# Attention stage without GpSimd: segments joined by a doubling scan between TensorE transposes

## The chip, the core and the metric

The kernel runs on one core of one Trainium2 chip. The metric is the device time of an execution in microseconds. Five engines work side by side, each through its own queue of instructions in program order: TensorE (PE, its weight loads PEld), VectorE (DVE), ScalarE (ACT), GpSimd (POOL) and SyncE (SP), which issues most DMAs. They are ordered among each other by semaphores alone.

## What is computed

Three layers follow one another: a gated linear attention, a dense layer with a rational activation, and a layer with one expert per token. The change is in the attention. There are 4 batches of 8 heads, 768 steps and 48 channels, all in float32:

```python
mag = np.sqrt(a_re * a_re + a_im * a_im)
scale = np.minimum(mag, 0.999) / (mag + 1e-06)
a_re_n, a_im_n = (a_re * scale, a_im * scale)
...
for t in range(S):
    ...
    new_re = ar * S_re - ai * S_im
    new_im = ar * S_im + ai * S_re
    kv = np.einsum('bhd,bhe->bhde', k[:, :, t], v[:, :, t])
    S_re, S_im = (new_re + kv, new_im)
    y[:, :, t] = np.einsum('bhd,bhde->bhe', q[:, :, t], S_re)
```

The gates a are complex and are normalised to a magnitude of at most 0.999. Instead of stepping through time, the kernel forms the running product r of the gates from step 0 to t, multiplies q by r and k by the inverse of r, and is left with a causal linear attention in chunks of 128 steps, which are matrix products.

## The kernel before

**Layout.** For the gates a batch lies on 128 partitions: 8 heads times 16 segments of J = 48 steps. A partition holds its 48 steps by 48 channels, 2304 elements, for each quantity. A segment is cut into G = 6 blocks of JB = 8 steps. `unit` has three planes for each of two batches in turn: u1 and u2 are the real and imaginary part of the gate, u0 is a work plane and then minus u2.

**Stages of a batch.** `squares` on ScalarE and `magnitude` on VectorE form the squared magnitude; `rsqrt` on ScalarE (Ln, Exp, Square) a first inverse root, and on VectorE a Newton step (L717, L718). `scale` makes the factor from it with the limit 0.999 and the 1e-06 (two passes with one input, L724 and L725, and one with two), and `make_gates` multiplies a with it. `minus` writes -u2. `scan` runs seven steps inside all blocks at once: L377 and L378 multiply, L379 adds. VectorE scans four blocks of a segment and GpSimd (`scan_last`) the other two. `join_blocks` chains the six block ends into `prefix`, in five iterations of `times` (L361 to L364, four small passes). The segment ends then have to be chained over the 16 segments of a head, which lie on different partitions: SP writes them to DRAM (`gather_ends`) and reads them back with a head per partition, `join_segments` runs 14 iterations of `times` on 8 partitions (VectorE for the first two batches, GpSimd for the others), and `spread_carries` takes the result through DRAM into `seg_carry`. `carry_in` multiplies it into the block prefixes, and six passes over the whole batch multiply the prefixes into the gates: products with the real part on VectorE (`apply_carry`, L737, L741), those with the imaginary part on GpSimd (L558, L560), then a difference and a sum (L743, L744). `norm_squares`, `norm`, `norm_inverse` form 1/|r|^2; `make_k` (L756 to L761) writes the k side of `tilde` on VectorE, and `make_q` (L567) the q side on GpSimd, 4608 elements each.

**Matrix part.** TensorE transposes `tilde` in 24 groups of four (L912), first the k side, into four PSUM banks; `copy_transposes` (L634 on ScalarE, L775 on VectorE) takes them to `kT` and `qT`, one group in two on either engine after batch 0. Then six chunks of 128 steps follow: `scores` (L862) and a transposed k (L871, copied by `copy_ktok`), `mask` on VectorE (L767, two halves), `outputs` (L885, L886) and the state (L893), and `copy_outputs` on ScalarE, which also issues the stores of x (L655).

**Order.** Every engine's list is written out by hand in its `step`, where batch i's matrix part stands beside the gates of batches i+1 and i+2: VectorE has the Newton step, gates, carry and scan between the masks of the chunks, and ends its step with `make_k` and its share of the copies. TensorE starts the transposes of a batch after the last outputs of the one before. In the last batch's step `round` on ScalarE and `split` on VectorE also prepare the weights of the next layer in seven pieces (L108, L113), which SP loads once the buffers of q and k are free. All buffers of the stage share one arena: t0 to t3 lie in `tilde`, so `carry_in` of a batch waits for the transposes of the one before.

Of the kernel before, what the change touches and what calls it, by code (L numbers as in the profile page):

```python
# [5 lines left out]
ALU = mybir.AluOpType  # L6
# [5 lines left out]
MAG_MAX = 0.999  # L12
RANGE = 2.0 ** -16
# [4 lines left out]
def _constants(nc, ctx):  # L18
# [8 lines left out]
    q_one = sb("q_one", [P, 1])  # L27
    in_range = sb("in_range", [P, 48])
# [4 lines left out]
    with nc.Block() as block:  # L33

        @block.gpsimd
        def _(pool):
            nc.gpsimd.memset(eps[:, :], EPS)
            nc.gpsimd.memset(q_one[:, :], 1.0 + EPS)
            nc.gpsimd.memset(in_range[:, :], 1.0)
# [8 lines left out]
    return dict(ident=ident, causal=causal, eps=eps, q_one=q_one,  # L48
# [141 lines left out]
def _attention_phase(nc, q, k, v, a_re, a_im, x_cols, arena, consts, weights):  # L190

# [15 lines left out]
    ends_dram = nc.dram_tensor("segment_ends", [P, C2], f32).ap()  # L215
    carry_dram = nc.dram_tensor("segment_carries", [P, C2], f32).ap()

    with ExitStack() as ctx:
# [9 lines left out]

        unit = arena("unit", 0, [2, J, 3, D])

# [8 lines left out]
        probs = arena("probs", VT + NC * HD, [2, H, P])  # L241
# [6 lines left out]
        def ends_of(par):  # L248


            spare = unit[:, par, :, 0, :]
            return (spare[0:H, 0:2 * SEG, :].rearrange("h (s c) d -> h s c d", c=2),
                    spare[:, 2 * SEG:2 * SEG + 2, :], spare[:, 2 * SEG + 2:2 * SEG + 4, :])

        def blocks(t):
# [6 lines left out]

        xout = sb("xout", [ODD + D, 2, HH, P])

# [3 lines left out]
        one = sb("one", [H, 2, D])  # L268
        seg_carry = sb("seg_carry", [P, 2, D])
# [7 lines left out]
        pG = pb("pG", [P, 512])  # L277

        a_loaded = sem("a_loaded")
# [5 lines left out]
        rsqrt_ready = sem("rsqrt_ready")  # L285
        unit_ready = sem("unit_ready")
        minus_ready = sem("minus_ready")
        scan_done = sem("scan_done")
        last_scan_done = sem("last_scan_done")
        one_ready = sem("one_ready")  # L290
        one_stored = sem("one_stored")
        prefix_ready = sem("prefix_ready")
        carry_made = sem("carry_made")
        ends_stored = sem("ends_stored")
        ends_loaded = sem("ends_loaded")
        carry_stored = sem("carry_stored")
        carry_loaded = sem("carry_loaded")
        block_carry_ready = sem("block_carry_ready")
        cross_ready = sem("cross_ready")
# [4 lines left out]
        norm_used = sem("norm_used")  # L304
# [16 lines left out]
        pool_step = sem("pool_step")  # L321
        join_step = sem("join_step")
# [4 lines left out]
        early = {s: sem(f"early_{n}") for n, s in dict(squares_ready=squares_ready, sum_ready=sum_ready,  # L327
                                                       rsqrt_ready=rsqrt_ready, unit_ready=unit_ready).items()}

        def span(half):  # L330
            return slice(0, J) if half is None else slice(half * J // 2, (half + 1) * J // 2)

        def done(s, half):
            return early[s] if half == 0 else s

        def gate_parts(par, half=None):
            return (unit[:, par, span(half), n, :] for n in range(3))
# [4 lines left out]

# [12 lines left out]

        def times(T, chain, dst, before, own, pre_a, pre_b):

            def part(c):
                return before[:, c, :].unsqueeze(1).broadcast_to([before.shape[0], 2, D])
            n = before.shape[0]  # L360
            T.tensor_tensor(pre_a[0:n], part(0), own, ALU.mult)  # L361
            chain.link(T.tensor_tensor(pre_b[0:n], part(1), own, ALU.mult))
            T.tensor_tensor(dst[:, 0, :], pre_a[0:n, 0, :], pre_b[0:n, 1, :], ALU.subtract)
            return T.tensor_tensor(dst[:, 1, :], pre_a[0:n, 1, :], pre_b[0:n, 0, :], ALU.add)  # L364


        GV = G - 2

        def scan(eng, T, chain, b, par, g0, g1, done):

            U = unit[:, par, :, :, :].rearrange("p (g j) c d -> p g j c d", j=JB)[:, g0:g1]
            scan_a, scan_b = (t[:, g0:g1] for t in scan_temporaries(par))
            eng.wait_ge(minus_ready, b + 1)
            for j in range(1, JB):
                def part(c):
                    return U[:, :, j - 1, 1 + c, :].unsqueeze(2).broadcast_to([P, g1 - g0, 2, D])
                T.tensor_tensor(scan_a, part(0), U[:, :, j, 1:3, :], ALU.mult)  # L377
                chain.link(T.tensor_tensor(scan_b, part(1), U[:, :, j, 0:2, :], ALU.mult))  # L378
                last = T.tensor_tensor(U[:, :, j, 1:3, :], scan_a, scan_b, ALU.add)  # L379
                if j < JB - 1:  # L380
                    chain.link(last)
            last.then_inc(done, 1)

        def join_segments(eng, T, chain, b, par):

            ends, pre_a, pre_b = ends_of(par)
            eng.wait_ge(ends_loaded, (b + 1) * 16)
            for s in range(1, SEG - 1):
                last = times(T, chain, ends[:, s, :, :], ends[:, s - 1, :, :], ends[:, s, :, :], pre_a, pre_b)
                if s < SEG - 2:  # L390
                    chain.link(last)
            last.then_inc(carry_made, 1)

        ACT_GROUPS = [g for g in range(2 * NG) if g % 2 == 0]
        DVE_GROUPS = [g for g in range(2 * NG) if g not in ACT_GROUPS]

        def copiers(b):
# [1779 lines left out]
```

## Time and profile before

| | us |
|---|---|
| median of 3 runs | 1135.67 (1135.06 to 1135.74) |
| the profiled execution | 1132.66 |
| its span, first to last instruction | 1130.7 |
| its busy time: PE / DVE / ACT / POOL | 757.4 / 853.8 / 568.8 / 710.2 |
| attention stage, to its last matmul | about 516 |

Busy time counts an instruction from its start to its end by the profiler, whether it computes or waits inside. The lists of waits count the idle time of an engine ahead of an instruction and name what ended it. A timeline row has the start in microseconds from the start of the span, the duration, the engine, the line, the operation with what it writes and reads, how many instructions were merged (x2), and in brackets the idle time before it. Two passes on VectorE without a wait between them overlap by a little in these rows, so steps are taken from start to start.

### The profile page before, as it was taken

The numbers are of one execution on the slowest core, as the hardware profiler recorded it, in microseconds if no ns is written. First come the engines' busy times: TensorE is split into PE (matmuls) and PEld (weight loads), VectorE is DVE, ScalarE is ACT, GpSimd is POOL, SyncE is SP. The second block draws the span as 40 slices with busy tenths as digits, with TensorE's granted clock in tenths as the row PEclk, the third lists the DMA queues.
The fourth block names the chain that finished last, engine by engine and source line by source line (L and its number), as shares of the span: only waits on it lengthen the run. The fifth ranks groups of instructions, "written<-read, shape, count | busy, mean of one in ns | idle before, by whom it ended". The sixth has DMA issues, their size and how long they took to land. (4 is left out here: it accounts for less than half of the span.)

```text
span 1130.7 us, 13937 instructions
## 1 busy us (share of the span) xinstructions
PE 757.4 (67%) x4370; PEld 644.3 (57%) x4371; DVE 853.8 (76%) x1110; ACT 568.8 (50%) x810; POOL 710.2 (63%) x676
## 2 busy tenths in 40 slices
PE   0000068545743583493999899899899998943996
PEld 0000058434743573493788788788787787732886
DVE  4868968987778756862887887987888879734873
ACT  4121293234432423362776576676685666622772
POOL 0623682989798970301887587696696686821663
PEclk9999995657856796697999999999999999955998
DMA  6200202222002212242000010010000000047690
GB/s 209 84 7 0 83 3 100 101 43 100 19 14 57 88 33 56 112 135 74 4 2 28 1 57 1 1 57 1 29 28 0 29 1 1 28 160 285 230 333 26
DMA packets 65874, 74.03 MB, mean 65 GB/s; under 512 B 33744, under 2 KB 57808, under 8 KB 63376
## 3 DMA queue, kind: packets, MB, share of 16 engines
q1 hardware_dynamic: 53520, 67.67, 17.9%
q10 hardware_dynamic: 9984, 4.72, 1.7%
q0 software_dynamic: 2304, 0.81, 0.3%
q8 instruction: 34, 0.56, 0.2%
q14 instruction: 32, 0.26, 0.1%
HBM read 61.77 MB, written 17.75 MB: 70 GB/s over the span
## 5 line engine op out<-in xcount | busy, mean ns | idle before, releaser
L912 PE MATMUL pT<-ident,tilde 128*96 128x128 f32 x192 | 31.8, 316 | 206.3 <-DVE tilde L761 200.0
L912 PEld LDWEIGHTS pT<-ident,tilde 128*96 128x96 f32 x192 | 24.3, 146 | 211.0 <-issue 141.7
L1337 POOL TENSOR_TENSOR g_lo<-g,g_hi 128x512 fp32r<-128x512 f32 x96 | 124.2, 1294 | 20.7 <-ACT g_hi L1411 20.3
L1612 PE MATMUL pH<-xT_hi,w_in_hi 128*128 128x512 f32 x288 | 120.0, 417 | 17.6 <-DVE xT_lo L1567 15.9
L1329 POOL TENSOR_TENSOR habs<-lin,habs 128x512 f32<-128x512 f32 x96 | 124.3, 1295 | 8.0
L1326 POOL TENSOR_SCALAR lin<-habs,coef 128x512 f32<-128x512 f32 x96 | 75.5, 786 | 84.2 <-ACT habs L1393 83.2
L1613 PE MATMUL pH<-xT_lo,w_in_hi 128*128 128x512 f32 x288 | 118.0, 410 | 0.0
L1614 PE MATMUL pH<-xT_hi,w_in_lo 128*128 128x512 f32 x288 | 117.7, 409 | 0.0
L1625 PE MATMUL pY<-g_hi,w_out_hi 128*128 128x512 f32 x288 | 115.7, 402 | 1.8 <-POOL g_lo L1337 1.6
L1627 PE MATMUL pY<-g_lo,w_out_hi 128*128 128x512 f32 x288 | 114.7, 398 | 0.0
L1626 PE MATMUL pY<-g_hi,w_out_lo 128*128 128x512 f32 x288 | 114.2, 397 | 0.0
L1393 ACT ACTIVATE habs<-pH 128x512 f32<-128x512 f32 x96 | 57.7, 601 | 107.7 <-PE pH L1614 107.6
L862 PE MATMUL pS<-qT,kT 96*128 96x128 f32 x384 | 69.3, 341 | 61.6 <-DVE probs L767 54.9
L1483 DVE TENSOR_TENSOR g<-g,pH 128x512 f32<-128x512 f32 x96 | 65.8, 686 | 57.5 <-ACT g L1394 57.0
L862 PEld LDWEIGHTS pS<-qT,kT 96*128 96x128 f32 x384 | 62.0, 247 | 63.7 <-DVE probs L767 56.1
L567 POOL TENSOR_TENSOR tilde<-qin,unit 128x4608 f32<-128x4608 f32 x4 | 44.6, 11162 | 60.1 <-DVE t L757 60.1
L1394 ACT ACTIVATE g<-pH,coef 128x512 f32<-128x512 f32 x96 | 74.4, 775 | 0.0
L1484 DVE SCALAR_TENSOR_TENSOR g<-g,coef,pH 128x512 f32<-128x512 f32 x96 | 71.8, 748 | 3.4
L1493 DVE SCALAR_TENSOR_TENSOR g<-g,coef,pR 128x512 f32<-128x512 f32 x96 | 71.8, 748 | 3.4
L1612 PEld LDWEIGHTS pH<-xT_hi,w_in_hi 128*128 128x128 f32 x288 | 56.5, 196 | 31.0 <-issue 16.0
L1403 ACT ACTIVATE pR<-habs,q_one 128x512 f32<-128x512 f32 x96 | 66.7, 695 | 9.9 <-POOL habs L1329 9.6
L174 POOL TENSOR_TENSOR expert_lo<-expert_raw,expert_hi (+1 forms) x16 | 43.4, 2732 | 43.7 <-ACT expert_hi L166 33.1
(225 smaller groups left out, 2268.1 us busy)
## 6 DMA issues: line engine op xcount, KB each, us to landing
expert_raw<-in_moe_w_dram SPq DMA_DIRECT2D x16, 1536.0 KB, 8.1
are<-in_a_re_dram SPq DMA_DIRECT2D x4, 1152.0 KB, 5.2
aim<-in_a_im_dram SPq DMA_DIRECT2D x4, 1152.0 KB, 7.6
qin<-in_q_dram SPq DMA_DIRECT2D x4, 1152.0 KB, 5.3
vt<-in_v_dram SPq DMA_DIRECT2D x24, 192.0 KB, 3.9
kin<-in_k_dram SPq DMA_DIRECT2D x4, 1152.0 KB, 7.5
x_cols<-xout ACTq DMA_DIRECT2D x48, 96.0 KB, 2.1
out_dram<-rows SPq DMA_DIRECT2D x6, 768.0 KB, 3.5
```

What stands on the lines that cost most here:

```text
L862: last = T.matmul(pS[hh][:, i * P:(i + 1) * P], kTf[:, cols], qTf[:, cols], start=True, stop=True)
L1326: nc.gpsimd.tensor_scalar(lin[:, t, :], habs[:, t, :], coef[:, 5:6], coef[:, 4:5], ALU.mult, ALU.add).then_inc(lin_ready, 1)
L1329: nc.gpsimd.tensor_tensor(quad[:, t, :], lin[:, t, :], habs[:, t, :], ALU.mult).then_inc(quad_ready, 1)
L1337: nc.gpsimd.tensor_tensor(g_lo[:, f % RG, :], g[:, f % RG, :], g_hi[:, f % RG, :].bitcast(f32), ALU.subtract).then_inc(g_split, 1)
L1394: nc.scalar.activation(g[:, f % RG, :], pH[f % 2][:, :], ACT.Identity, scale=coef[:, 3:4], bias=coef[:, 2:3]).then_inc(poly_ready, 1)
L1484: V.scalar_tensor_tensor(p, p, coef[:, 1:2], pH[f % 2][:, :], ALU.add, ALU.mult).then_inc(h_used, 1)
L1612: T.matmul(pH[f % 2][:, :], w_in_hi[:, k, fs], xT_hi[:, par, k, :], start=(k == 0), stop=False)
L1613: T.matmul(pH[f % 2][:, :], w_in_hi[:, k, fs], xT_lo[:, par, k, :], start=False, stop=False)
L1614: last = T.matmul(pH[f % 2][:, :], w_in_lo[:, k, fs], xT_hi[:, par, k, :], start=False, stop=(k == KD - 1))
L1625: T.matmul(pY[d][:, :], w_out_hi[:, f, ds], g_hi[:, f % RG, :], start=(f == 0), stop=False)
L1626: T.matmul(pY[d][:, :], w_out_lo[:, f, ds], g_hi[:, f % RG, :], start=False, stop=False)
L1627: last = T.matmul(pY[d][:, :], w_out_hi[:, f, ds], g_lo[:, f % RG, :], start=False, stop=(f == NF - 1))
```

## The change

GpSimd keeps two memsets of the stage; all its passes go to VectorE, whose `scan` now covers all six blocks. The transfers through DRAM go. In their place TensorE transposes the 128 segment ends to 48 partitions (`turn_ends`), VectorE joins all 16 segments of all heads there in four rounds in which the reach doubles (1, 2, 4, 8), and TensorE transposes the result back (`turn_carries`); `carry_in` reads it from PSUM. The gates take three passes of `scalar_tensor_tensor` after the Newton step, and the factor with 1e-06 is made by ScalarE (`shrink`). TensorE transposes the q side first, since `make_q` now stands ahead of `norm` and `make_k`. ScalarE copies all groups, in three parts with `shrink` and `minus` of the next batch between them; only in the last batch does VectorE copy half of the k side. The scan of batch i+1 stands ahead of the first mask of batch i, and gates are made one batch ahead. SP loads a of batch 0 in halves and k of batch 0 ahead of v. The weights' splits of the last batch stand one mask earlier.

```diff
...
+            def shrink(b, half=None):
+                u0, u1, u2 = gate_parts(b, half)
+                act.wait_ge(slope_ready, nth(b, half))
+                nc.scalar.activation(u0, u1, ACT.Identity, scale=-EPS, bias=consts["one"][:, 0:1]).then_inc(shrink_ready, 1)
...
+                copy_transposes(i, range(0, NG - 3))
+                if follow:
+                    shrink(i + 1)
+                copy_transposes(i, range(NG - 3, NG + 4))
+                if follow:
+                    minus(i + 1)
+                copy_transposes(i, range(NG + 4, 2 * NG))
                 copy_ktok(i, 0)
-                if scan_follows:
-                    rsqrt(i + 2, par)
                 for c in range(NC):
                     if c < NC - 2:
                         copy_ktok(i, c + 1)
-                    if follow and c == NC - 1:
+                    if follow and c == NC - 2:
                         norm_inverse(i + 1)
+                    if look and c == NC - 1:
+                        rsqrt(i + 2)
                     copy_outputs(i, c)
...
+            def gates(b, half=None):
+                u0, u1, u2 = gate_parts(b, half)
+                part = part_of(half)
+                dve.wait_ge(shrink_ready, nth(b, half))
+                chain.link(V.scalar_tensor_tensor(u1, u2, MAG_RANGE, u0, ALU.min, ALU.mult))
+                V.scalar_tensor_tensor(u2, aim[:, part, :], MAG_MAX, u1, ALU.mult, ALU.mult).then_inc(im_ready, 1)
+                V.scalar_tensor_tensor(u1, are[:, part, :], MAG_MAX, u1, ALU.mult, ALU.mult).then_inc(unit_ready, 1)
...
+            def join_segments(b):
+                X = chain_of_ends
+                pre_a, pre_b = join_temporaries(b % 2)
+                dve.wait_ge(ends_turned, b + 1)
...
+                chain.link(V.tensor_copy(X[:, :, :, 1:SEG], ends_bank[:, :, :, 0:SEG - 1]))
+                reach = 1
+                while reach < SEG:
+                    n = SEG - 1 - reach
...
+                    own = X[:, :, :, 1 + reach:SEG]
+                    V.tensor_tensor(pre_a[:, :, :, 0:n], part(0), own, ALU.mult)
+                    chain.link(V.tensor_tensor(pre_b[:, :, :, 0:n], part(1), own, ALU.mult))
+                    V.tensor_tensor(own[:, 0], pre_a[:, 0, :, 0:n], pre_b[:, 1, :, 0:n], ALU.subtract)
+                    last = V.tensor_tensor(own[:, 1], pre_a[:, 1, :, 0:n], pre_b[:, 0, :, 0:n], ALU.add)
+                    reach *= 2
...
+            def step(i):
+                chain.restart()
+                b = i + 1
+                slope(b)
+                newton(b)
+                gates(b)
+                scan(b)
+                mask(i, 0)
+                join_blocks(b)
+                mask(i, 1)
+                join_segments(b)
+                carry_in(b)
+                apply_re(b)
+                mask(i, 2)
+                apply_im(b)
+                mask(i, 3)
+                make_q(b)
+                mask(i, 4)
+                norm(b)
+                if b + 1 < B:
+                    magnitude(b + 1)
                 mask(i, 5)
...
+                make_k(b)
+
+            def last_step(i):
+                copy_transposes(i)
+                for c in range(NC):
+                    mask(i, c)
+                    for n in W_PIECES[c - 1] if c else ():
+                        weights["split"](dve, n)
...
+            def turn_ends(b):
+                pe.wait_ge(ends_ready, b + 1)
+                for c in range(2):
+                    last = T.transpose(pT[0][0:D, c * P:(c + 1) * P], prefix[:, G - 1, c, :], ident[:, :])
+                last.then_inc(ends_turned, 1)
...
+            def step(i):
+                follow = i + 1 < B
+                transposes(i)
+                scores(i, 0)
+                scores(i, 1)
+                if follow:
+                    turn_ends(i + 1)
+                pe.wait_ge(v_loaded, (i + 1) * 16 * NC)
+                outputs(i, 0)
+                if follow:
+                    turn_carries(i + 1)
...
```

What moves on VectorE, first at the end of one batch's step and the start of the next. Before, `make_k` (L757 to L761) is followed by VectorE's share of the copies, and the next batch's masks come before its gates:

```order
L760 TENSOR_TENSOR kin<-t_87,kin 128x2304
L761 TENSOR_TENSOR tilde<-kin,unit 128x4608
L775 COPY kT<-pT 96x4x128
L775 COPY kT<-pS 96x4x128
...
L775 COPY qT<-pS 96x4x128
L348 ISA
L711 SCALAR_TENSOR_TENSOR unit<-unit 128x48x48
L767 TENSOR_TENSOR probs<-pS,causal 128x512 x4
L717 SCALAR_TENSOR_TENSOR unit<-unit 128x48x48
L718 SCALAR_TENSOR_TENSOR unit<-unit 128x48x48
```

In the change (`make_k` is L652 to L656, `mask` L662) the gates and the whole scan (L570 to L572, seven times) follow at once:

```order
L655 TENSOR_TENSOR kin<-t_89,kin 128x2304
L656 TENSOR_TENSOR tilde<-kin,unit 128x4608
L339 ISA
L539 SCALAR_TENSOR_TENSOR unit<-unit 128x48x48
L544 SCALAR_TENSOR_TENSOR unit<-unit 128x48x48
L550 SCALAR_TENSOR_TENSOR unit<-unit 128x48x48
L551 SCALAR_TENSOR_TENSOR unit<-aim,unit 128x48x48
L552 SCALAR_TENSOR_TENSOR unit<-are,unit 128x48x48
L570 TENSOR_TENSOR unit<-unit 128x12x48
...
L662 TENSOR_TENSOR probs<-pS,causal 128x512 x2
```

The copies are gone from VectorE there, and between one `make_k` and the next nothing of VectorE's is left on another engine but `shrink` and `minus`.

On ScalarE, the same place in the change, from `copy_outputs` of the last chunk (L465) and `rsqrt` (L422 to L424) on; before, the first copy of a group (L634) came right behind the last stores (L655), and `rsqrt` inside the next step:

```order
L422 ACTIVATE unit<-unit 128x48x48
L423 ACTIVATE unit<-unit 128x48x48
L424 ACTIVATE unit<-unit 128x48x48
L465 ACTIVATE xout<-pY 112x512
L473 DMA x_cols<-xout 48x4x128 x2
L339 ISA
L454 COPY qT<-pT 96x4x128 x2
L454 COPY qT<-pS 96x4x128 x2
...
L454 COPY qT<-pT 96x4x128
L429 ACTIVATE unit<-unit,one 128x48x48
```

`shrink` (L429) has nine copies ahead of it, and those have `rsqrt` of the batch after and the last outputs ahead of them.

## Rows read from the trace of the kernel before

**Rows 1.** windows by stage: length, busy PE PEld DVE ACT POOL (instructions), clock, DMA share, GB/s.

```profile
0.00:141.50 141.50, 0.02 (x1) 0.07 (x3) 107.06 (x115) 35.72 (x24) 54.52 (x64) 1.00 0.23 77
141.50:265.40 123.90, 71.01 (x488) 62.33 (x488) 105.85 (x128) 51.97 (x55) 91.67 (x91) 0.67 0.20 59
265.40:375.60 110.20, 58.73 (x488) 54.17 (x488) 85.75 (x63) 42.00 (x43) 98.57 (x107) 0.70 0.17 45
375.60:467.90 92.30, 49.54 (x488) 46.04 (x488) 61.63 (x35) 30.43 (x37) 51.15 (x65) 0.76 0.20 54
```

**Rows 2.** list of waits: engine, line, releaser; us in total, times, longest.

```profile
PE pT L912 <- DVE tilde L761: 200.0, 4, 141.5
POOL t L549 <- DMA seg_carry<-segment_carries: 53.7, 4, 24.7
DVE probs L767 <- PE pS L862: 30.7, 25, 4.0
```

**Rows 3.** timeline of GpSimd and VectorE, `tilde` and prefix passes.

```profile
124.25 12.27 POOL L567 TENSOR_TENSOR tilde<-qin,unit 128x4608 f32<-128x4608 f32 x1 [30.46 <-DVE t L757]
...
126.80 14.53 DVE L761 TENSOR_TENSOR tilde<-kin,unit 128x4608 f32<-128x4608 f32 x1
...
260.43 4.96 DVE L761 TENSOR_TENSOR tilde<-kin,unit 128x4608 f32<-128x4608 f32 x1
...
315.60 2.56 DVE L737 TENSOR_TENSOR t<-unit,prefix 128x2304 f32<-128x2304 f32 x1 [1.53 <-POOL prefix L553]
318.07 7.44 DVE L741 TENSOR_TENSOR t<-unit,prefix 128x2304 f32<-128x2304 f32 x1
```

**Rows 4.** timeline of VectorE: last scan steps of a batch and a mask.

```profile
352.25 0.56 DVE L379 TENSOR_TENSOR unit<-unit 128x384 f32<-128x384 f32 x1
...
353.90 0.56 DVE L379 TENSOR_TENSOR unit<-unit 128x384 f32<-128x384 f32 x1
354.38 1.28 DVE L767 TENSOR_TENSOR probs<-pS,causal 128x512 f32<-128x512 f32 x2
```

**Rows 5.** timeline of VectorE: one iteration of `join_segments` to the next.

```profile
69.43 0.25 DVE L361 TENSOR_TENSOR unit<-unit 8x96 f32<-8x96 f32 x1
...
70.23 0.24 DVE L361 TENSOR_TENSOR unit<-unit 8x96 f32<-8x96 f32 x1
```

**Rows 6.** timelines of ScalarE and VectorE: first pass, and first scan pass.

```profile
10.52 1.16 ACT L602 ACTIVATE unit<-are 128x1152 f32<-128x1152 f32 x1 [6.67 <-DMA aim<-in_a_im_dram]
...
35.99 0.56 DVE L377 TENSOR_TENSOR unit<-unit 128x384 f32<-128x384 f32 x1 [1.23 <-ACT unit L616]
```

**Rows 7.** timeline of ScalarE: a full pass and the copies of groups.

```profile
65.41 2.12 ACT L611 ACTIVATE unit<-unit 128x2304 f32<-128x2304 f32 x1
...
142.57 1.95 ACT L634 COPY kT<-pT 96x512 f32<-96x512 f32 x2 [21.31 <-PE pT L912]
144.31 2.01 ACT L634 COPY kT<-pS 96x512 f32<-96x512 f32 x2
```

**Rows 8.** timelines of PE and ScalarE, and a window: chunks of scores.

```profile
296.99 1.12 PE L862 MATMUL pS<-qT,kT 96*128 96x128 f32 x8
...
303.16 0.83 ACTq L655 DMA_DIRECT2D x_cols<-xout  x2
...
313.53 2.07 PE L862 MATMUL pS<-qT,kT 96*128 96x128 f32 x8 [4.45 <-DVE probs L767]
...
323.92 0.82 ACTq L655 DMA_DIRECT2D x_cols<-xout  x2
...
313.50:322.30 8.80, 8.77 (x57) 8.02 (x57) 7.27 (x3) 4.09 (x7) 8.66 (x5) 0.50 0.10 24
```

**Rows 9.** timeline of PE: the last batch.

```profile
467.93 1.94 PE L912 MATMUL pT<-ident,tilde 128*96 128x128 f32 x8 [25.02 <-DVE tilde L761]
...
482.15 1.13 PE L862 MATMUL pS<-qT,kT 96*128 96x128 f32 x8 [1.15 <-ACT qT L634]
...
516.38 0.19 PE L933 MATMUL pY<-causal,least 128*1 128x1 f32 x2 [0.78 <-ACT xout L647]
```

More of the change, by code:

```diff
@@ L12 @@
 MAG_MAX = 0.999
+MAG_RANGE = 1.0 / MAG_MAX
 RANGE = 2.0 ** -16
@@ L367, in _attention_phase @@
[L367 to L397, printed above, removed]
@@ L686, in _ @@
             act.wait_ge(consts["ready"], consts["count"])
-            for half in range(2):
-                squares(0, 0, reused=False, half=half)
-            for half in range(2):
-                rsqrt(0, 0, half)
-            for half in range(2):
-                minus(0, 0, half)
-            squares(1, 1, reused=False)
-            rsqrt(1, 1)
-            norm_squares(0, 0)
-            norm_inverse(0)
-            minus(1, 1)
-            copy_transposes(0)
-            batches(act, step)
+            for i in range(-1, B):
+                step(i)
             for n in range(2):
@@ new lines, in blocks_of, with join_blocks @@
+            def blocks_of(b):
+                return unit[:, b % 2, :, :, :].rearrange("p (g j) c d -> p g j c d", j=JB)
+            def join_blocks(b):
+                U = blocks_of(b)
+                pre_a, pre_b = (t[:, 0] for t in scan_temporaries(b % 2))
+                chain.link(V.tensor_copy(prefix[:, 0, :, :], U[:, 0, JB - 1, 1:3, :]))
+                for g in range(1, G):
+                    last = times(prefix[:, g, :, :], prefix[:, g - 1, :, :], U[:, g, JB - 1, 1:3, :], pre_a, pre_b)
+                    if g < G - 1:
+                        chain.link(last)
+                last.then_inc(ends_ready, 1)
@@ new lines, in first_step @@
+            def first_step():
+                chain.restart()
+                for half in HALVES[0]:
+                    magnitude(0, half)
+                for half in HALVES[0]:
+                    slope(0, half)
+                for half in HALVES[0]:
+                    newton(0, half)
+                for half in HALVES[0]:
+                    gates(0, half)
+                scan(0)
+                join_blocks(0)
+                join_segments(0)
+                carry_in(0)
+                apply_re(0)
+                apply_im(0)
+                make_q(0)
+                norm(0)
+                magnitude(1)
+                make_k(0)
@@ L818, in _ @@
             V.memset(pY[ODD // 2:ODD, :], 0.0).then_inc(hole_ready, 1)
             dve.wait_ge(consts["ready"], consts["count"])
-            for half in range(2):
-                magnitude(0, 0, half)
-            for half in range(2):
-                rsqrt(0, 0, half)
-                scale(0, 0, half)
-                make_gates(0, 0, half)
-            scan(dve, V, chain, 0, 0, 0, GV, scan_done)
-            magnitude(1, 1)
-            join = Chain(dve, join_step)
-            join_segments(dve, V, join, 0, 0)
@@ L830, in _ @@
-            rsqrt(1, 1)
-            apply_carry(0, 0)
-            scale(1, 1)
-            norm(0)
-            make_gates(1, 1)
-            make_k(0, 0)
-            scan(dve, V, chain, 1, 1, 0, GV, scan_done)
-            def join_second():
-                join.restart()
-                join_segments(dve, V, join, 1, 1)
-            batches(dve, step, join_second)
+            first_step()
+            for i in range(B - 1):
+                step(i)
+            last_step(B - 1)
             dve.wait_ge(norm_ready, B)
@@ L924, in step @@
                     outputs(i, c)
-                if follow:
-                    transposes(i + 1)
-            transposes(0)
+            turn_ends(0)
+            turn_carries(0)
             pe.wait_ge(hole_ready, 1)
-            batches(pe, step)
+            for i in range(B):
+                step(i)
             pe.wait_ge(range_ready, 1)
```

505 lines of the change are left out of this document (205 added, 300 removed).

## Prediction, made before the change was run

> **What bounds the kernel now.** I read the busy shares first, then the busy time by stage, then the waits, then the engines' timelines side by side. The page's busy time names no engine (VectorE, DVE on the page, has 76%), so the stage has to be found. The change touches the attention stage alone, and cutting that stage at the moments when a batch's transposes start gives the first table [rows 1]: four stretches of 141.5, 123.9, 110.2 and 92.3 us, in each of which TensorE (PE) waits at the end for the k side of `tilde`. The list of waits says it in one line: 200.0 us in four waits, the first of 141.5 [rows 2]. The same view has 53.7 us of GpSimd (POOL) waiting for `seg_carry`, which travels through DRAM. So each stretch is a chain that ends in `make_k` on VectorE, and TensorE is idle or paced by it. In the stretches VectorE and GpSimd together are busy 161, 198, 184 and 113 us [rows 1]: more than the stretch in each of them, so they run side by side, or seem to.
>
> They do not quite. The q side of `tilde` on GpSimd runs from 124.25 for 12.27 us and ends at 136.5. The k side on VectorE starts at 126.80 and takes 14.53 us; the same pass takes 4.96 us at 260.43, which is 14.53 less the 9.7 us for which GpSimd's pass still ran. A prefix pass over 2304 elements is 2.56 us at 315.60, when it starts just ahead of GpSimd's L558, and 7.44 us at 318.07, behind it [rows 3]. So a large part of VectorE's busy time is waiting that the profile counts as work, and it stands in the chain.
>
> **The change, part by part.** Everything GpSimd did in the stage goes to VectorE, and the DRAM round trip becomes two pairs of TensorE transposes. So VectorE is the one chain, and I count it through. Clean prices: 0.25 us at 96 elements, 0.56 at 384, 2.56 at 2304, 4.96 at 4608 [rows 3, 4, 5], hence about 0.15 us and 1.05 ns an element.
>
> - Scan of all six blocks: one j of four blocks takes 1.65 us from pass to pass (352.25 to 353.90) [rows 4]; three passes of 192 more elements add 0.60. Seven times 2.25 is 15.75 us.
> - `join_blocks`: five iterations of 0.80 us (69.43 to 70.23, the same four passes) [rows 5] and a copy, 4.3 us.
> - `join_segments`: four rounds in place of fourteen. A round has two passes of N and two of N/2 elements, N being 224, 208, 176 and 112; against the 0.80 us for 96 and 48 that makes 1.20, 1.15, 1.05 and 0.85. With the copy from PSUM 4.65 us. No row shows such short strided runs: bounds 3.5 (a small pass at 0.2) and 8.
> - Two turns through TensorE, 1.5 us each. Bounds 0.5 and 4.0, the longest wait of a mask for scores [rows 2]; a turn is two matmuls, so I stay near the lower end.
> - `carry_in` 2.3 us, six prefix passes 15.0, the q side of `tilde` 4.95, `norm` 2.7, `magnitude` 2.5, `make_k` three passes and the k side, 12.75.
> - Two masks 1.2 us [rows 4], so six pairs 7.2, and 0.3 for one that scores reach late.
>
> **First batch.** The first ScalarE (ACT) pass waits to 10.52 for both loads of a, and the scan starts at 35.99 [rows 6]. With half loads and three gate passes instead of five, two of them half-price, the scan starts at 32.6 (bounds 29 and 36). From there 15.75 + 4.3 + 1.6 + 4.65 + 1.5 + 2.3 + 15.0 + 4.95 + 2.7 + 2.5, then 2.1 for the rest of `norm_inverse` (two ScalarE passes of 2.12 [rows 7] less `magnitude`), then 12.75: 70.1 us. The k side is ready at 102.7 instead of 141.4.
>
> **The other three.** From one `make_k` to the next. `slope` and `newton` 5.2; the gates, with `minus` behind the second of them, 8.3; then scan 15.75, masks 7.5, joining 4.3 + 4.65 + 1.5, `carry_in` 2.3, prefix 15.0, q side 4.95, `norm` 2.7, `magnitude` 2.5: 74.65. The first turn lies under a mask. On TensorE the turns stand ahead of the outputs of chunk 0 and of the scores of chunk 2; what is held up behind them is wanted by VectorE only after two prefix passes, so it costs nothing as long as those 5 us cover it. On SP the segment transfers go, and the loads of q and k are issued right behind the passes that free their buffers, some 75 us before they are read; nothing is added for them. Two waits on ScalarE come on top. `shrink` is queued behind nine copies. A copy is 0.88 us (142.57 to 144.31 is two) [rows 7]. In the second batch ScalarE has started copying 6 us before `make_k` ends, so no wait; in the third and fourth `rsqrt`, three passes of 2.15, and the last outputs stand ahead, copying starts 3.5 us before, nine copies end 4.5 after, and VectorE waits 1.6.
>
> The other wait is `norm_inverse` behind the outputs of chunk 3. From the first scores of a chunk until ScalarE is free it takes 7.0 us when TensorE has been busy (296.99 to 303.99) and 11.2 after an idle 4.45 us (313.53 to 324.74); over that burst the granted clock is 0.50, the level of 1.2 GHz [rows 8]. Between masks of 1.2 us and passes of 5 to 10, TensorE will idle some 3 us ahead of each chunk; I take the slow case, and `make_k` starts 3.3 us late instead of 1.0. The Trainium skill, TensorE: Matmul & The Clock Gate, section HAM oscillation, says that work broken by waits starts every burst at the low clock. By that rule the slow price holds in all three batches; by the fast row the sum would be 7 us less. The row at 313.53 agrees with it.
>
> So 74.65 + 3.3 + 12.75 = 90.7, then 92.3 twice (the last has no `magnitude`, but waits for the same `norm_inverse`). The last k side is ready at 102.7 + 90.7 + 2 x 92.3 = 378.0, where it is 467.9 now [rows 9]: 89.9 us less.
>
> **The last batch.** Now 24 groups are transposed and copied after that moment, until the scores at 482.15: 14.3 us [rows 9]. In the change the q side goes ahead of `make_k`'s end; twelve k groups remain, half of their copies on VectorE, and ScalarE's own last q copies: 9.3 us (bounds 7 and 14.3), 5.0 less. From the scores to the last matmul it is 34.2 us (482.15 to 516.38) [rows 9]. The splits of weights now stand one mask earlier in VectorE's queue, ahead of the mask for which TensorE waits; seven passes of 1.8 to 2.4 us by the prices above, of which most had the same place in time before. I add 3 (bounds 0 and 8).
>
> **Sum.** 89.9 + 5.0 - 3.0 = 91.9 us off the profiled execution (1132.66 us, span 1130.7); it lies 3.0 us under the median of the runs, 1135.67. Taken from the median: **1043.8 us**. What comes after the attention is the same code with the same data and is priced at nothing.
>
> **Rivals.** (1) *The long passes are real work.* If VectorE's 14.53 and 7.44 us came from its operands or from other traffic, they stay: two `tilde` passes cost 9.57 more each, four prefix passes 4.88 more each, 38.7 a batch and 155 in all, so 1199 us, slower than now. It decides from 23 us a batch. For it speaks that VectorE takes over what GpSimd was busy with for 296 us [rows 1]. Against it: 4.96 and 2.56 in the same stage [rows 3], and 14.53 ends just 4.8 us after GpSimd's pass. The Trainium skill, Perfetto Trace Analysis, section Optimizing Scalar/DVE Operations, says that moving work off a saturated VectorE to ScalarE or even GpSimd may make sense, which is the opposite of this change, and adds that GpSimd and VectorE share a port, so that moving work between them may not help. By the advice the time would be this rival's, by the port mine; the rows in 3 side with the port. Chance 0.03.
>
> (2) *Waits take the contention's place.* Six masks and two turns now stand in VectorE's single queue, and each can stop it for a burst of TensorE. Masks wait 30.7 us in 25 waits now, 1.2 each [rows 2]. If all eight points of a batch stop for 1.5 us, three batches lose 36: 1080 us. Against it: the passes between masks (5 to 16 us) are longer than a burst. Chance 0.12.
>
> (3) *It does less than counted here:* TensorE stays at the full clock, the halves land early, `shrink` never waits: 7 + 3 + 3 from the points above and 8 from shorter joins, 1023 us. Chance 0.04.
>
> (4) *It does not do what it says:* the stage shrinks, and the end does not follow. Nothing after the stage waits for a fixed time, so I leave 0.01 for no change.
>
> **Numbers.** My forecast has 0.80. Bounds above: joins (+3.4 a batch), turns (+2.5 each, a third of it likely), tail +5 and +5, of which I keep 20 us, since they will not all come; below, 18 of rival 3's 21. The range is 1026 to 1064, which leaves out rivals 1, 2 and 3. A measurement tells 0.2%, 2.3 us, from no change. Faster: 0.80 + 0.12 + 0.04 = 0.96; same 0.01; slower 0.03.
>
> **What would show it.** Right: the k side of `tilde` at 4.96 us in all four batches, prefix passes at 2.56; scan passes of about 0.76; transposes of the k side from 102.7, then every 91 to 92 us; waits of TensorE for `tilde` shorter than now; the wait for `seg_carry` gone. Wrong: any of these passes still at 7 or 14 us with GpSimd idle (rival 1), or masks with long waits for scores in every batch (rival 2). My own weakest terms are the join's short passes, the two ScalarE waits and the weights' place in the last batch.

## The result, and the profile after

The changed kernel takes 1031.58 us (median of four runs, 1028.66 to 1034.19) against 1135.70; the ratio is 0.9092, 95% interval 0.9073 to 0.9111. The profiled execution took 1031.78 us, its span 1030.0. Its last attention matmul starts at 413.79 instead of 516.38 us [rows 9], so the stage gives 102.6 us and the rest of the program is 1.9 us longer.

Busy time by stage, cut where a batch's k side is ready (stretch: us, then PE, PEld, VectorE, ScalarE, GpSimd busy, clock, DMA share, GB/s):

```profile
0.00:99.80 99.80, 9.89 (x45) 7.23 (x47) 79.98 (x93) 42.46 (x33) 1.41 (x15) 1.00 0.28 95
99.80:186.90 87.10, 62.19 (x479) 54.39 (x480) 83.13 (x96) 51.81 (x53) 0.00 (x0) 0.75 0.28 82
186.90:276.20 89.30, 64.16 (x494) 55.49 (x493) 83.15 (x96) 54.78 (x58) 0.00 (x0) 0.75 0.27 80
276.20:365.00 88.80, 65.83 (x515) 55.63 (x513) 80.82 (x94) 49.08 (x58) 0.00 (x0) 0.75 0.17 41
```

The stretches answer to [rows 1]. GpSimd's passes came on top of VectorE's, and VectorE's busy time still fell: over the four stretches from 360 to 327 us. It is now busy in 91 to 95% of each later stretch; before, the two engines' busy times added up to more than a stretch held.

The list of waits (engine, line, releaser; us, times, longest):

```profile
PE pT L803 <- DVE prefix L560: 51.9, 1, 51.9
...
PE pT L794 <- DVE tilde L639: 22.4, 1, 22.4
...
DVE t L652 <- ACT t L446: 8.0, 4, 2.6
...
DVE probs L662 <- PE pS L749: 4.1, 6, 1.3
...
DVE unit L550 <- ACT unit L429: 3.5, 2, 1.8
...
DVE t L616 <- PE pT L809: 2.0, 4, 0.5
```

TensorE's 200.0 us for `tilde` [rows 2] are 22.4, and the wait for `seg_carry` is gone. (The 51.9 us stand ahead of the first turn, where TensorE has nothing else.) VectorE's masks wait 4.1 us instead of 30.7. In the later batches what it waits for is small: `norm_inverse` (L652), `shrink` (L550) and the turns (L616). In the last batch's tail it also waits for the rounding of the weights, as the last two rows below show. The timeline of VectorE has these places:

```profile
31.69 0.76 DVE L570 TENSOR_TENSOR unit<-unit 128x576 f32<-128x576 f32 x1
...
52.57 0.40 DVE L593 COPY chain_of_ends<-pT 48x240 f32<-48x240 f32 x1 [0.78 <-PE pT L803]
...
57.79 0.66 DVE L616 TENSOR_TENSOR t<-pT,prefix 128x480 f32<-128x480 f32 x1 [0.54 <-PE pT L809]
59.98 2.56 DVE L625 TENSOR_TENSOR t<-unit,prefix 128x2304 f32<-128x2304 f32 x1
...
174.16 2.56 DVE L652 TENSOR_TENSOR t<-unit,t 128x2304 f32<-128x2304 f32 x1 [1.63 <-ACT t L446]
...
193.72 2.56 DVE L550 SCALAR_TENSOR_TENSOR unit<-unit 128x2304 f32<-128x2304 f32 x1 [1.76 <-ACT unit L429]
...
360.06 4.96 DVE L656 TENSOR_TENSOR tilde<-kin,unit 128x4608 f32<-128x4608 f32 x1
...
383.96 2.29 DVE L116 TENSOR_TENSOR w_in_lo<-w_in_raw,w_in_hi 128x2048 fp32r<-128x2048 f32 x1 [4.94 <-ACT w_in_hi L111]
...
406.86 3.43 DVE L116 TENSOR_TENSOR w_out_lo<-w_out_raw,w_out_hi 128x1536 fp32r<-128x1536 f32 x2 [6.71 <-ACT w_out_hi L111]
```

The prefix pass is 2.56 and the k side 4.96 us, where [rows 3] had 7.44 and 14.53. The last two rows are splits that stop VectorE for ScalarE's rounding, with masks queued behind them.

### The profile page after: what moved, and what is told of

The parts are those of the page before. It is cut to its first block and busy times, and to the rows that moved or that the text cites. A ratio compares the mean times of both kernels' runs of the same rounds, so it can differ in the third digit from the quotient of the medians.

```text
span 1030.0 us, 13692 instructions
## 1 busy us (share of the span) xinstructions
PE 776.0 (75%) x4386; PEld 650.5 (63%) x4387; DVE 812.2 (79%) x1140; ACT 603.1 (59%) x845; POOL 412.5 (40%) x367
## 5 line engine op out<-in xcount | busy, mean ns | idle before, releaser
L1513 PE MATMUL pH<-xT_hi,w_in_hi 128*128 128x512 f32 x288 | 119.5, 415 | 17.7 <-DVE xT_lo L1468 15.8
L749 PE MATMUL pS<-qT,kT 96*128 96x128 f32 x384 | 73.6, 355 | 34.3 <-DVE probs L662 25.5
L749 PEld LDWEIGHTS pS<-qT,kT 96*128 96x128 f32 x384 | 65.7, 259 | 37.4 <-DVE probs L662 27.0
L794 PE MATMUL pT<-ident,tilde 128*96 128x128 f32 x192 | 36.1, 333 | 62.9 <-ACT qT L454 32.7
L1513 PEld LDWEIGHTS pH<-xT_hi,w_in_hi 128*128 128x128 f32 x288 | 56.5, 196 | 30.3 <-issue 15.8
L1392 DVE SCALAR_TENSOR_TENSOR lin<-habs,pR 128x512 f32<-128x512 f32 x96 | 65.4, 681 | 6.7 <-ACT pR L1306 6.7
```

Source lines behind the costliest of these rows:

```text
L749: last = T.matmul(pS[hh][:, i * P:(i + 1) * P], kTf[:, cols], qTf[:, cols], start=True, stop=True)
L1513: T.matmul(pH[f % 2][:, :], w_in_hi[:, k, fs], xT_hi[:, par, k, :], start=(k == 0), stop=False)
```

## Experiments

Ratios are to the kernel before, with 95% intervals; "the changed kernel" has 0.9092. The experiments ran in other sessions, each with its own runs of the kernel before (medians of 1132.5 to 1136.0 us). A difference given in us is to the 1031.58 us above; worked out from the ratios it would differ by at most 1.5 us. In what follows "theory A" and "rival B" are those of the text in front of each result.

**GpSimd kept busy for nothing.**

```diff
...
+            pool.wait_ge(q_ready, 2)
+            for n in range(6):
+                nc.gpsimd.tensor_tensor(qin[:, :, :], qin[:, :, :], qin[:, :, :], ALU.subtract).then_inc(pool_done, 1)
+                pool.wait_ge(pool_done, n + 1)
...
```

> The changed kernel, with GpSimd doing six useless passes (x - x over 2304 elements, two inputs) on the q buffer of batch 1 from the moment the q side of that batch is written (about 165 us) until they are done; the load of q of batch 2, which needs that buffer, waits for them and stands last in SP's list. Everything else, the result too, is as in the changed kernel. Theory A (GpSimd and VectorE share access, so a pass of either is slowed while the other runs): GpSimd's passes take 6.8 to 7.4 us each as before the change, so they cover about 165 to 208 us, and VectorE loses 0.65 to 0.78 us for each us of that: its passes there read 5 to 7.5 us (2304 elements) and up to 14 (the k side) instead of 2.55 and 4.96, and the time is 1031.6 + 25 (15 to 35) = 1057 us. Outside the stretch all passes stay clean. Rival B (the long passes were real work or came from other traffic): passes stay at 2.55 and 4.96 us, 1031.6 within 3 us.

Measured, one run: 1049.91 us, 18 more; the stretch of the second batch alone, which holds the six passes, is 18.6 us longer (99.80 to 205.46). Timelines of GpSimd and VectorE in this run:

```profile
165.00 35.64 POOL L408 TENSOR_TENSOR qin<-qin 128x2304 f32<-128x2304 f32 x6 [162.41 <-DVE tilde L646]
```

```profile
171.47 3.92 DVE L653 SCALAR_TENSOR_TENSOR in_range<-unit,in_range 128x48 f32<-128x48 f32 x1
175.31 2.54 DVE L541 SCALAR_TENSOR_TENSOR unit<-unit 128x2304 f32<-128x2304 f32 x1
177.78 1.27 DVE L669 TENSOR_TENSOR probs<-pS,causal 128x512 f32<-128x512 f32 x2
...
184.19 6.27 DVE L660 SCALAR_TENSOR_TENSOR t<-t,t 128x2304 f32<-128x2304 f32 x1
190.49 6.27 DVE L662 TENSOR_TENSOR kin<-t,kin 128x2304 f32<-128x2304 f32 x1
196.79 8.67 DVE L663 TENSOR_TENSOR tilde<-kin,unit 128x4608 f32<-128x4608 f32 x1
```

Theory A holds, and the rows say more than it: a pass over 48 elements, 0.21 us alone, took 3.92. It did not run slower, it stood still. The k side ends 4.82 us after GpSimd's last pass (its clean length is 4.96), at 205.46 against 200.64. So the passes take turns whole: GpSimd's pass of some 3.8 us here (6.27 less VectorE's own 2.5), then VectorE's. A pass that gets in first is not slowed (2.54 at 175.31), and GpSimd waits instead. The masks, with one operand in PSUM, ran at their usual 1.27 us. The trace before reads the same way: GpSimd's two prefix passes have 7.45 and 7.38 us, 2.5 of each VectorE's pass, and 323.06 + 2.45 is the end of the 7.44 us pass in [rows 3].

```profile
315.64 7.45 POOL L558 TENSOR_TENSOR t<-unit,prefix 128x2304 f32<-128x2304 f32 x1
323.06 7.38 POOL L560 TENSOR_TENSOR t<-unit,prefix 128x2304 f32<-128x2304 f32 x1
```

The Trainium skill, SBUF — State Buffer, section SBUF: two separate sides, describes this: a VectorE operation with two SBUF inputs and a GpSimd one hold the shared ports for the whole instruction, and the other is blocked, not slowed. These rows agree.

**The q side back on GpSimd.**

```diff
+            def make_q(b):
+                pool.wait_ge(run_ready, b + 1)
...
-                make_q(b)
```

> The changed kernel with one pass per batch given back to GpSimd: the q side of the transposed operand (4608 elements). VectorE then waits for ScalarE's two squares (4.3 us less a mask of 1.2) where it made the q side. Theory A (shared access): GpSimd's pass takes 11 to 12 us, of which 4 run while VectorE waits; over the other 7 VectorE loses 0.78 of the time, 5.5 us, against 4.96 less 3.1 = 1.9 us saved: about +3.5 us a batch, 1045 us (1036 to 1056); norm, magnitude and the first passes of the k side read 4 to 7 us instead of 2.55. Rival B (work moved off a saturated VectorE is saved): 1.9 us less a batch, 1024 us, clean passes.

Measured: 1044.68 us, 0.9214 (0.9191 to 0.9238), the time that theory A gave. Of the passes that it named only `norm` is long, 6.73 to 8.24 us in the four batches; `magnitude` and the k side stay clean. First batch, both engines:

```profile
75.27 9.94 POOL L407 TENSOR_TENSOR tilde<-qin,unit 128x4608 f32<-128x4608 f32 x1 [72.68 <-DVE unit L643]
...
79.39 8.24 DVE L648 SCALAR_TENSOR_TENSOR unit<-unit,t 128x2304 f32<-128x2304 f32 x1 [4.20 <-ACT t L449]
```

GpSimd ends at 85.21 and `norm` 2.42 us later: it stood for 5.8 us. The pass that VectorE does in 4.95 us takes GpSimd 9.94, so giving it away costs more than it saves even on an engine with nothing else to do: the first batch's stretch is 5.2 us longer, the other three 1.5 to 2.1 us each.

**One part alone, in the kernel before:** `make_q` goes from GpSimd's list to VectorE's, behind `make_k`.

```diff
-                    make_q(i + 1, 1 - par)
...
                     make_k(i + 1, 1 - par)
+                    make_q(i + 1, 1 - par)
```

> The kernel before, with one part of the change alone: the q side of the transposed operand is made by VectorE behind the k side instead of by GpSimd beside it. Theory A (shared access): the k side reads 4.96 us in all four batches instead of 14.53 twice or so (39.0 us in four passes), -19 us in all, and the q side costs 4.96 us four times, +20, so VectorE's chain hardly changes; GpSimd's list is 11 us a batch shorter, so its other passes start earlier: 1128 us (1112 to 1140). Rival B (the long k side was real work): k side still 9.7 us in the mean, and 20 us of q side on top, 1150 us or more.

Measured: 1113.02 us, 0.9804 (0.9770 to 0.9838). The two passes by line, min/median/max ns:

```profile
L751 DVE TENSOR_TENSOR tilde<-kin,unit x4: 4957/4959/5229, 127.4 to 440.2; 128x4608 f32<-128x4608 f32 x4
L757 DVE TENSOR_TENSOR tilde<-qin,unit x4: 4951/5041/5345, 132.5 to 445.1; 128x4608 f32<-128x4608 f32 x4
```

Rival B is out. The gain is 20 us where 8 was expected (within the range). To the end of the last k side VectorE is as busy as before (358.9 us, 360.3 before), as theory A had it; what fell is its waiting. Its waits for GpSimd are 3.9 us instead of 14.7 (L727, before L737 and L743), so GpSimd's shorter list accounts for about half of the gain. Shorter waits for the transposes and for ScalarE are most of the rest; what shortened those was not tried. The waits of VectorE for GpSimd, in this run and in the kernel before:

```profile
DVE t L727 <- POOL prefix L553: 3.9, 1, 3.9
```

```profile
DVE t L737 <- POOL prefix L553: 9.7, 3, 4.3
...
DVE unit L743 <- POOL t L560: 5.0, 1, 5.0
```

**Serial join.**

```diff
...
-                while reach < SEG:
...
+                for s in range(1, SEG - 1):
...
+                    own = X[:, :, :, s + 1:s + 2]
...
```

> The changed kernel with the 16 segments joined one after the other on the 48 partitions (14 iterations of four small passes) instead of by four doubling rounds; the turns through TensorE stay. Theory A (VectorE is the one chain, every us on it counts in each batch): 14 iterations of about 0.80 us and a copy, 11.6 instead of 4.7 us, four times: +27 us, 1059 us (1050 to 1066). Rival B (the join hides beside something else, ScalarE or TensorE): less than 5 us more.

Measured: 1049.34 us, 0.9257 (0.9227 to 0.9287), +17.8. An iteration takes 0.59 us (53.24 to 53.83 below), not the 0.80 of [rows 5] with six times the elements; 8.7 us from the copy to the end instead of 4.7, four times, is +16. Theory A holds, with too high a price for an iteration.

```profile
53.24 0.18 DVE L598 TENSOR_TENSOR unit<-chain_of_ends 48x16 f32<-48x16 f32 x1
...
53.83 0.18 DVE L598 TENSOR_TENSOR unit<-chain_of_ends 48x16 f32<-48x16 f32 x1
```

**Five-pass gates.**

```diff
-                chain.link(V.scalar_tensor_tensor(u1, u2, MAG_RANGE, u0, ALU.min, ALU.mult))
...
+                V.tensor_scalar(u0, u2, MAG_MAX, 1.0, ALU.mult, ALU.min)
+                chain.link(V.tensor_scalar(u1, u2, -EPS, 1.0, ALU.mult, ALU.add))
+                chain.link(V.tensor_tensor(u1, u0, u1, ALU.mult))
...
```

> The changed kernel with the gates made in five passes on VectorE as before the change (two with one input, three with two) and no shrink on ScalarE. Theory A: two half-price passes more, about 2.6 us a batch and 10 in all, less the waits for shrink (1.76 us in batches 2 and 3, some of the first batch's): +7 us, 1038 us (1034 to 1042). Rival B (shrink's place among the copies costs as much as the passes saved): 1031.6 within 2 us.

Measured: 1037.84 us, 0.9156 (0.9133 to 0.9179): +6.3, theory A. Its trace has the last k side 7.6 us later than the changed kernel's (372.61 against 365.02), but the tail behind it is 3.2 us shorter: 37.15 us from the first scores to the last matmul, 40.4 in the changed kernel. The rows of TensorE in this run come first, then those of the changed kernel; the last row of each is a window with the columns of [rows 1]:

```profile
381.00 1.13 PE L746 MATMUL pS<-qT,kT 96*128 96x128 f32 x8 [1.19 <-DVE kT L668]
...
402.65 1.16 PE L746 MATMUL pS<-qT,kT 96*128 96x128 f32 x8 [2.00 <-DVE probs L659]
...
418.15 0.19 PE L833 MATMUL pY<-causal,least 128*1 128x1 f32 x2 [0.78 <-ACT xout L465]
...
402.65:409.88 7.23, 7.23 (x83) 6.93 (x84) 5.08 (x5) 3.84 (x7) 0.00 (x0) 1.00 0.03 8
```

```profile
373.41 1.13 PE L749 MATMUL pS<-qT,kT 96*128 96x128 f32 x8 [1.19 <-DVE kT L671]
...
395.07 1.65 PE L749 MATMUL pS<-qT,kT 96*128 96x128 f32 x8 [2.00 <-DVE probs L662]
...
413.79 0.19 PE L836 MATMUL pY<-causal,least 128*1 128x1 f32 x2 [0.78 <-ACT xout L465]
...
395.07:402.28 7.21, 7.21 (x49) 6.96 (x50) 5.08 (x5) 2.71 (x4) 0.00 (x0) 0.54 0.00 1
```

TensorE waited 2.00 us for the same mask in both. Behind it the granted clock was 1.00 here and 0.54 in the changed kernel, where the next 7 us went almost wholly at 1.2 GHz, half of 2.4. What decides between the two is not shown.

**Copies shared in every batch.**

```diff
-            return b == B - 1 and g >= NG and g % 2 == 1
+            return g >= NG and g % 2 == 1
...
                 gates(b)
+                copy_transposes(i)
```

> The changed kernel with VectorE copying half of the k groups (six) in every batch, ahead of its scan, instead of ScalarE alone (before the change it copied twelve of 24). Theory A (every us on VectorE counts, ScalarE has slack): six copies of 1.02 us in three batches, +18 us, 1050 us (1044 to 1056). Rival B (ScalarE's copies pace the scores, so sharing them pays): 1031.6 or less.

Measured: 1051.99 us, 0.9269 (0.9240 to 0.9297): +20.4, theory A. So in the last three runs (serial join, five-pass gates, shared copies) what VectorE was given came back in the time.

**Splits back at their place.**

```diff
-                    for n in W_PIECES[c - 1] if c else ():
+                    for n in W_PIECES[c - 2] if c > 1 else ():
```

> The changed kernel with the weights' splits of the last batch one mask later in VectorE's list, where they stood before the change. Theory A (in the changed kernel the masks of chunks 2 to 5 stand behind splits that wait for ScalarE's rounding, 4.9, 2.5 and 6.7 us, and TensorE waits for those masks): the tail from the first scores to the end of the stage falls from 40.7 to about 35 us, 1026 us (1024 to 1029). Rival B (the tail is paced by the loads and the rounding of the weights, or the gain is lost because the next layer waits for the splits): 1031.6 within 1.5 us.

Measured: 1029.12 us, 0.9060 (0.9038 to 0.9083). In total it can hardly be told from the changed kernel, but in the rows the tail from first scores to last matmul is 34.2 us (375.61 to 409.83) where it was 40.4 (373.41 to 413.79): theory A, as far as the tail goes. The start of the tail was 2.2 us later with the same code ahead of it; 1.3 of that are waits for `norm_inverse` (2.64, 2.15 and 2.64 us here, 1.63, 1.83 and 2.64 there). So one profile of a stage is good to about 2 us. The other 2.4 us of the 6.2 are lost behind the tail: from its last matmul to the next layer's first it takes 18.2 us here and 16.0 in the changed kernel. It takes 18.3 in the next run too, whose splits stand where the changed kernel has them, so the splits' place does not explain it, and rival B's second half has no support here. The granted clock was 1.00 through this tail, too, so the 6.2 us are not the splits' alone: the run with five-pass gates has 37.15 us with the splits at the changed kernel's place and the clock at 1.00. The rows of TensorE, and a window over the tail:

```profile
375.61 1.13 PE L749 MATMUL pS<-qT,kT 96*128 96x128 f32 x8 [1.19 <-DVE kT L671]
...
409.83 0.19 PE L836 MATMUL pY<-causal,least 128*1 128x1 f32 x2 [0.78 <-ACT xout L465]
...
375.60:409.80 34.20, 32.88 (x392) 31.01 (x392) 21.59 (x20) 21.11 (x28) 0.00 (x0) 1.00 0.42 134
```

**Shrink earlier.**

```diff
-                copy_transposes(i, range(0, NG - 3))
+                copy_transposes(i, range(0, NG - 5))
...
-                copy_transposes(i, range(NG - 3, NG + 4))
+                copy_transposes(i, range(NG - 5, NG + 4))
```

> The changed kernel with shrink on ScalarE behind seven copies instead of nine. Theory A: VectorE's wait for it, 1.76 us in batches 2 and 3, is two copies of 0.89 us and goes: -3.5 us, 1028 us (1027 to 1030). Rival B (the two copies that now stand behind shrink delay minus, the k copies and then the first mask by as much): 1031.6 within 1 us.

Measured: 1036.16 us, 0.9121 (0.9098 to 0.9144): no gain. The wait for `shrink` is gone, and the scan waits for `minus` instead, now nine copies behind `shrink` instead of seven: 2.12, 2.31 and 2.31 us. ScalarE, then VectorE:

```profile
102.23 2.22 ACT L429 ACTIVATE unit<-unit,one 128x2304 f32<-128x2304 f32 x1 [2.61 <-DVE unit L539]
```

```profile
204.64 0.76 DVE L570 TENSOR_TENSOR unit<-unit 128x576 f32<-128x576 f32 x1 [2.31 <-ACT unit L434]
```

In the second batch this is rival B's effect, made by my edit: ScalarE comes to `shrink` too early, stands 2.61 us, and then has two more copies ahead of `minus`, which starts at 112.33 instead of 110.61. In the third and fourth batch `minus` is not held up: it starts 16.3 us after the first copy, as in the changed kernel. There VectorE's wait for `shrink` (1.76 us, then 0.61 for `minus`) had hidden most of the wait for `minus`.

**Norm first.**

```diff
-                    if follow and c == NC - 2:
+                    if follow and c == NC - 3:
                         norm_inverse(i + 1)
...
                 make_q(b)
-                mask(i, 4)
                 norm(b)
+                mask(i, 4)
```

> The changed kernel with norm ahead of the mask of chunk 4 on VectorE, and norm_inverse ahead of the copy of chunk 3's outputs on ScalarE. Theory A (VectorE waits 1.6, 1.8 and 2.6 us at the end of batches 1 to 3 because norm_inverse is queued behind outputs that TensorE delivers late): these waits fall to about 0.3, -5 us, 1026.5 us (1025 to 1029). Rival B (the outputs that are held up 4.3 us delay the state, the last outputs and so the next batch's transposes or the last mask by as much): 1031.6 within 1.5 us.

Measured: 1041.38 us, 0.9170 (0.9146 to 0.9195), slower. In batches 1 to 3 the waits for `norm_inverse` fall under 0.9 us, but the copy of chunk 3's outputs behind it comes 4.4 us later (171.89 instead of 167.49 in the first), ScalarE starts the q copies later, and `shrink` is queued behind nine of them. VectorE:

```profile
195.39 2.56 DVE L550 SCALAR_TENSOR_TENSOR unit<-unit 128x2304 f32<-128x2304 f32 x1 [5.16 <-ACT unit L429]
...
287.44 2.56 DVE L550 SCALAR_TENSOR_TENSOR unit<-unit 128x2304 f32<-128x2304 f32 x1 [6.43 <-ACT unit L429]
```

The first of these stages is 1.9 us shorter than in the changed kernel (99.94 to 185.17), but the two behind it are 1.4 and 2.9 us longer. This is what rival B described, at a higher price: 1041.4 us, not 1031.6.

**All three moves together:**

> The three moves together: splits later, shrink behind seven copies, norm ahead of the mask of chunk 4 with norm_inverse ahead of the outputs of chunk 3. Theory A (each wait stands by itself on VectorE's chain): the gains add, -5.5, -3.5 and -5, 1017.5 us (1014 to 1023). Rival B (removing one wait uncovers the next): at most 7 us in all, 1024 or more.

Measured: 1038.80 us, 0.9151 (0.9127 to 0.9175), so rival B, and the three together are slower than none of them. `shrink` is late by 4.75 and 3.44 us, `minus` by 2.1 to 2.4.

**Shrink and minus earlier, splits later.** Against shrink_earlier, `minus` moves too:

```diff
...
-                copy_transposes(i, range(NG - 5, NG + 4))
+                copy_transposes(i, range(NG - 5, NG + 1))
...
```

> The changed kernel with splits later, shrink behind seven copies and minus moved up with it, six copies behind shrink instead of seven (the run that moved shrink alone left eleven copies between the two, and the scan waited 2.1 to 2.3 us for minus). Theory A: the waits for shrink (1.76) and for minus (0.61) go in batches 2 and 3, -4.7 us, and the tail is 6.2 us shorter as in the run that moved the splits: 1021 us (1017 to 1025). Rival B (ScalarE's list is so full that any move shows up as another wait of VectorE): 1027 or more.

Measured: 1023.68 us, 0.9025 (0.8999 to 0.9051): theory A, short by 2.7 us. `shrink` and `minus` cost no wait over 0.5 us in any batch. (Between `shrink` and `minus` the earlier run had nine copies, not the eleven of the expectation.)

**The same, with norm_inverse ahead of the stores:**

```diff
...
+                if between is not None:
+                    norm_inverse(between)
                 act.wait_ge(y_copied, b * NC + c + 1)
...
```

> The kernel of both_earlier, with norm_inverse on ScalarE moved by one step only: ahead of the issue of chunk 3's two stores, behind the copies of its outputs and of the state. Theory A (the issue takes 0.87 us of ScalarE just when norm is ready, and nothing waits for the stores): VectorE's wait for norm_inverse falls by 0.9 us in batches 1 to 3, -2.6 us against both_earlier, 1018 us (1014 to 1023). Rival B (the wait for norm_inverse is set by norm itself, or by TensorE's clock in chunk 3): as both_earlier within 1 us.

Measured: 1021.88 us, 0.9006 (0.8980 to 0.9032). The waits for `norm_inverse` are 1.14, 0.78 and 2.14 us instead of 1.61, 2.30 and 2.64, 2.5 us less in all, as theory A had it. But the last k side ends at 360.60 us where it ended at 360.72, so the stage gained nothing in these two profiles: the first batch is 0.8 us longer, and in the last one a mask waits 2.05 us for scores instead of 0.74. In the total the two kernels can't be told apart, and rival B's 1 us is not excluded. Both are faster than the changed kernel. VectorE's second wait and its last one for TensorE in this run:

```profile
260.68 2.56 DVE L652 TENSOR_TENSOR t<-unit,t 128x2304 f32<-128x2304 f32 x1 [0.78 <-ACT t L446]
...
403.70 0.14 DVE L735 TENSOR_SCALAR bad<-pY 1x1 int32<-1x1 f32 x1 [2.82 <-PE pY L836]
```

How the 102.6 us of the stage divide among the end of the mutual waiting, the transfers through DRAM and the shorter join was not measured. Only the q side's move was tried alone, 20 us in the kernel before.

## Why the prediction was right, and where it was off

The sign, the mechanism and the size were right: 1043.8 us forecast, 1031.6 measured, inside the range and near its lower end. Against the profiled execution it was 1040.8 against 1031.8; the other 3 us are the place of each profiled run beside its median. Point by point:

- *Long passes are waiting.* This was right. It is shown by the passes (4.96 and 2.55 us in all batches) and by the runs that put GpSimd to work again. Rival 1 is out.
- *VectorE is the one chain.* This was right, by the three runs that put work on it. The scan (15.8 us, 31.69 to 47.47), the join (4.7) and the k side were priced to within 0.1 us.
- *First batch.* 99.8 instead of 102.7 us. The scan began 0.9 us earlier, and the two turns took 0.78 and 0.54 us instead of 1.6 and 1.5: **the turns were mis-sized** by a factor of two to three; the measured values lie close to the lower bound of 0.5.
- *Later batches.* 87.1, 89.3 and 88.8 us instead of 90.7, 92.3 and 92.3, of which 1.0 each is the turn. The wait for `shrink` was right (1.76 for 1.6, none in the second batch). **The wait for `norm_inverse` was too high**: 1.63 and 1.83 us instead of 3.3. In the last batch, which has no `magnitude` (2.5 us), the forecast let this wait make up for it, so 5.8 us; it was 2.64, with 1.1 us of mask waits ahead of it.
- *The low clock.* The three bursts ahead of `norm_inverse` did start low: eight score matmuls took 1.64, 1.95 and 2.07 us behind idle times of 2.63, 2.79 and 5.04, against 1.13 in the tail, and the granted clock from the scores to the free ScalarE was 0.67 to 0.69, a mix of 1.2 and 2.4 GHz. The price here was 10.1 to 10.4 us from scores to a free ScalarE, not 11.2. These three bursts agree with the Trainium skill's rule (TensorE: Matmul & The Clock Gate, section HAM oscillation) that the prediction names. Not every burst behind a wait starts low: the one at 402.65 in the run with five-pass gates, behind 2.00 us, went at the full clock.
- *The tail.* From the k side to the scores 8.4 us (9.3 forecast). From there it took 40.4 instead of 37.2: the splits' place cost 6.2 us and not 3, as the run that moved them back shows. About 3 of that is the wait for ScalarE that a split carries into the queue ahead of a mask: with it and the clock at 1.00 the tail took 37.15 us. So the 3 fits, but partly by luck, since I had priced the passes and not that wait. **The other 3.2 us is a fall of the granted clock that the tail was forecast without**: 0.54 from 395.07 to 402.28, behind 2.00 us of idle TensorE.
- *Rival 2* (masks and turns wait): 4.1 and 2.8 us in all, not 36. Rival 2 is out.

Terms of 13.9 us too much ahead of the scores, 3.2 too little in the tail and 1.9 in the rest of the program make the 9 us. The 1.9 us need no cause in the change: the rest of the program takes 614.3 us in the trace before and 616.2 after, but 617.4 in the run that gives VectorE the q side in the kernel before, whose code there is unchanged.

## What to carry over

When an engine's passes are long in one place and short in another, subtract: if the excess ends with a pass of another engine, the two may exclude each other. For VectorE's and GpSimd's passes with both inputs in SBUF they did here, so their busy times are to be added up as if of one engine. Moving an instruction in a full queue paid only when what is due behind it moved as well: `shrink` alone gave nothing, with `minus` it lost its wait. Price an instruction that is moved ahead of a critical one with the wait that it brings along, not with its length, and look whether TensorE's clock falls during that wait.

## What was not expected

The two-input passes of VectorE and GpSimd here do not slow each other by a share; they alternate whole, down to a 48-element pass that took 3.92 us instead of 0.21. GpSimd's own pass over 4608 elements takes 9.94 us against VectorE's 4.95, and one such pass per batch, left on GpSimd beside a saturated VectorE, cost 13 us in all. A round trip from VectorE through two TensorE transposes and back leaves VectorE idle for only 0.41 to 0.78 us. And behind the same 2.00 us of idle TensorE the granted clock was 0.54 in one kernel and 1.00 in another, which is 3.2 us of the stage.
